# Pooled attention before two routed expert layers: q and k arrive turned, pooling in place, logits from turned x, other routing groups

## The chip, the core and the metric

The kernel runs on one core of a Trainium2 chip. TensorE multiplies into eight PSUM banks (at most 512 fp32 columns each), VectorE (DVE), ScalarE (ACT) and GpSimd (POOL) work on SBUF, the first two on PSUM as well, and SyncE (SP) issues most DMAs. Every engine runs its own instructions in order; semaphores tie them together. The metric is device time in microseconds (us) of one execution, lower is better.

## The reference

```python
k_p = k.reshape(B, H, Sp, pool, D).mean(axis=3)      # pool = 8: 576 keys become 72
v_p = v.reshape(B, H, Sp, pool, D).mean(axis=3)
scores = scale * np.matmul(q, k_p.transpose(0, 1, 3, 2))
scores = scores - np.max(scores, axis=-1, keepdims=True)
attn = np.exp(scores)
attn = attn / (np.sum(attn, axis=-1, keepdims=True) + 1e-09)
x = np.matmul(attn, v_p)           # (4, 8, 576, 64), then laid out as (2304, 512)
...
noisy_logits = x @ w_gate + np.log1p(np.exp(x @ w_noise)) * noise
top2 = np.argpartition(-noisy_logits, 2, axis=1)[:, :2]
...                                # softmax over the two, weights top2_w
h = np.maximum(x[mask] @ w1[e], 0.0)                 # 8 experts, 512 -> 1024 -> 512
out[mask] += top2_w[mask, k, None] * (h @ w2[e])
...
h = np.maximum(x @ w1b[e], 0.0)                      # 4 experts, every token
out += p[:, e:e + 1] * (h @ w2b[e])                  # p: normalised domain_probs
```

All arrays are fp32. The expert products run as three fp32r products each (high x high, high x low, low x high parts).

## The kernel before

There are 2304 tokens in 18 tiles of 128 and three stages. Stage A computes attention, logits and the routing, and scatters every token's row of x twice into `x_sorted`, a list in HBM with one section per expert. Stage B works through 128-row tiles of these lists with the expert of each, and writes `y_sorted`. Stage D gathers each token's two rows, adds them with their weights and runs the second expert layer on all tokens. The change is in stage A and at its end.

**Tiles.** Nine tiles cover two batches (`TPP`); the fifth of the nine has 64 tokens of either batch, and its scores and values are computed twice, once per batch (`parts`). Within a batch, a tile takes every fourth of 512 tokens (`token_rows`).

**Stage A, per batch.** k and v are loaded with 96 pooled keys on partitions (`kv_load`, three slots `kv`). Eight raw rows are summed in three steps of adds: the first on GpSimd (`kv_add`, L433; for batch 0 on VectorE, L1130) into `t1`, the others on VectorE (`kv_pool`, L1133 to L1151). The pooled k is turned on TensorE (`kv_turn`, L604) and copied by ScalarE (`kv_copy`) so that the head dimension lies on partitions. v is turned as well (L602), only to be multiplied by the gate and noise weights (`gate_columns`, L612): the products are extra columns of the value blocks `vbig`, `VC` = 82 columns per head, and so the logits come out of the values product. `vbig` has for every chunk of 96 keys two head blocks, one of them masked to zero (`by_order`, `v_gate`).

**Stage A, per tile.** q is loaded with tokens on partitions, turned on TensorE (`q_turn`, L545, L542) for two tiles at a time and copied and scaled by ScalarE (`q_copy`, L849). Scores are eight products with 64 contracted rows and 72 columns (L557), one per head. VectorE takes the row maximum (L1099) and subtracts it (L1102); ScalarE takes the exponential (L856); TensorE turns the result in six chunks (`e_turn`, L566); ScalarE copies it (L862); TensorE multiplies with the value blocks (`values`, L578); VectorE divides by the row sums into `x_sb` (L1117), divides the gate columns (L1119) and sums them over heads to logits (L1123).

**The loops** of TensorE, ScalarE and VectorE are written out by hand: in turn `s`, scores of tile s+1, turning of tile s, values of tile s-1. Pieces for the next batches lie at turns set by `KV_BASE`.

**Routing.** When a group of tiles (`GROUPS`) has its logits, ScalarE computes the softplus, VectorE selects the top two (`select`), TensorE counts ranks (`ranks`), VectorE computes positions (`places`), and GpSimd scatters the rows, two indirect DMAs per tile (L447). Between these GpSimd subtracts the high parts of the first expert's weights (`low_first`, L441). After the last group, VectorE computes the table of tiles, SP writes padding rows behind every list (L363) and a filler into the tail of `y_sorted` (L365), and ScalarE loads the rows of the first tile of stage B when all scatters have landed.

**Hand-over.** TensorE turns those rows (L686), ScalarE copies them (`x_hi`, L952) and VectorE takes the low part (L1321). ScalarE waits for the filler (`y_filled`) ahead of its first `x_hi`.

## Time and profile before

| | us |
|---|---|
| median of 3 runs (lowest to highest) | 1586.67 (1584.01 to 1588.85) |
| profiled execution, its own time | 1594.2 |
| its span | 1592.5 |
| TensorE busy | 1473.4 (93%) |
| TensorE weight loads | 1306.4 (82%) |
| VectorE busy | 548.7 (34%) |
| ScalarE busy | 277.2 (17%) |
| GpSimd busy | 475.5 (30%) |
| mean granted TensorE clock | 0.942 of full |

The profile is of one execution. Its views are the page (shares, 40 slices, costliest groups), busy time by windows, instructions in order of time, groups by source line, and DMA issues. Times count from the span's start. An fp32 product appears as two records and two weight loads, a transpose as one; the "x" count of a row counts records. A row of a group tells the engine's busy time, the mean duration in ns, and the idle time just before with what ended it. L numbers are lines of the kernel.

### The profile page before, as it was taken

Reading aid. Unit: us, or ns where it says so; the run is one execution under the profiler, and the core shown is the slowest. Engines: PE = TensorE matmul, PEld = TensorE weight load, DVE = VectorE, ACT = ScalarE, POOL = GpSimd, SP = SyncE. Lnnn points to the kernel's source line nnn. Section 1 sums busy time; section 2 is a strip of 40 time slices with the busy share of each in tenths; the row PEclk is TensorE's granted clock in tenths of the full one; section 3 lists DMA queues with packets and bytes.
Section 4 is the critical chain, followed back from the end, with each engine's and each line's share of the span. In section 5 each row is a group of like instructions: output and inputs, shape, how many; then the busy total and the mean of one; then the engine's idle time right before and its main releaser. Section 6 shows DMA issues by size and latency. Waiting matters only on the chain.

```text
span 1592.5 us, 22217 instructions
## 1 busy us (share of the span) xinstructions
PE 1473.4 (93%) x7376; PEld 1306.4 (82%) x7377; DVE 548.7 (34%) x1011; ACT 277.2 (17%) x538; POOL 475.5 (30%) x193
## 2 busy tenths in 40 slices
PE   4987846999999999997599999999999999999999
PEld 4886735888888888886489999999999999999998
DVE  4545362112211221121343333333333333333333
ACT  1322111222222222221351011110111101110110
POOL 2324152583572562800642220122202222022200
PEclk9776657999999999999699999999999999999999
DMA  9441045332332432511620000000000000000002
GB/s 232 124 136 71 24 151 193 120 126 92 125 119 73 144 109 81 176 42 48 178 87 27 27 3 24 26 26 26 1 25 26 26 26 0 26 26 0 0 14 106
DMA packets 60890, 115.03 MB, mean 72 GB/s; under 512 B 9744, under 2 KB 22032, under 8 KB 60688
## 3 DMA queue, kind: packets, MB, share of 16 engines
q1 hardware_dynamic: 42992, 73.57, 14.8%
q10 hardware_dynamic: 12096, 22.03, 4.0%
q0 software_dynamic: 5760, 18.88, 3.6%
q8 instruction: 26, 0.43, 0.1%
q14 instruction: 16, 0.13, 0.0%
HBM read 89.81 MB, written 28.84 MB: 75 GB/s over the span
## 4 chain that ended last, share of the span: by engine, by line
PE 50%; another core or an unknown queue 0%; issue 0%; DVE 0%; POOL 0%; DMA 0%; ACT 0%; ACTq 0%; DVEq 0%; POOLq 0%
PE banks L784 25%; PE banks L801 25%; PE banks L770 1%; POOL y_pair L517 0%; DMA y_pair<-y_sorted,y_pos_int 0%; ACT y_pair L1028 0%; DVE x2T L1378 0%; ACT x2T L1022 0%; DVE y_pair L1372 0%; DVE hD L1384 0%; DVE acc L1398 0%; ACTq L999 0%; DVEq L1398 0%; ACTq L1002 0%
## 5 line engine op out<-in xcount | busy, mean ns | idle before, releaser
L1398 DVE SCALAR_TENSOR_TENSOR acc<-banks,prob_norm,acc 128x512 f32<-128x512 f32 x270 | 201.9, 748 | 154.1 <-PE banks L801 154.1
L705 PE MATMUL banks<-expert_w,xT 128*128 (+1 forms) x960 | 231.7, 397 | 6.7 <-DVE xT L1321 6.7
L731 PE MATMUL banks<-expert_w,hT 128*128 (+1 forms) x960 | 224.4, 389 | 2.8 <-issue 2.8
L705 PEld LDWEIGHTS banks<-expert_w,xT 128*128 128x128 f32 x960 | 178.9, 190 | 44.1 <-issue 7.3
L784 PE MATMUL banks<-x2T,unit_w_even 128*128 128x384 f32 x1152 | 214.3, 340 | 0.0
L731 PEld LDWEIGHTS banks<-expert_w,hT 128*128 128x128 f32 x960 | 180.2, 188 | 40.3 <-issue 3.0
L784 PE MATMUL banks<-x2T,unit_w_odd 128*128 128x384 f32 x1152 | 208.6, 335 | 0.0
L784 PEld LDWEIGHTS banks<-x2T,unit_w_even 128*128 128x128 f32 x1152 | 205.4, 191 | 3.4
L1384 DVE SCALAR_TENSOR_TENSOR hD<-banks,hD 128x384 fp32r<-128x384 f32 x192 | 97.9, 552 | 314.0 <-ACT hD L1042 314.0
L801 PE MATMUL banks<-unit_w_even,hD 128*128 128x512 f32 x864 | 205.9, 391 | 0.0
L801 PE MATMUL banks<-unit_w_odd,hD 128*128 128x512 f32 x864 | 205.4, 391 | 0.0
L784 PEld LDWEIGHTS banks<-x2T,unit_w_odd 128*128 128x128 f32 x1152 | 202.3, 188 | 3.7
L1042 ACT ACTIVATE hD<-banks 128x384 fp32r<-128x384 f32 x192 | 84.1, 490 | 672.6 <-PE banks L784 672.6
L801 PEld LDWEIGHTS banks<-unit_w_odd,hD 128*128 128x128 f32 x864 | 161.5, 188 | 32.0
L801 PEld LDWEIGHTS banks<-unit_w_even,hD 128*128 128x128 f32 x864 | 161.2, 188 | 32.0
L493 POOL TENSOR_TENSOR expert_w<-raw_weights,zeros 128x2048 f32 x28 | 100.8, 3599 | 193.7 <-PE banks L731 173.4
L1339 DVE COPY y_rows<-banks 128x512 f32<-128x512 f32 x40 | 27.7, 692 | 333.9 <-PE banks L731 333.9
L496 POOL TENSOR_TENSOR expert_w<-raw_weights,expert_w 128x2048 f32 x28 | 129.0, 4608 | 5.4 <-POOL expert_w L493 5.4
L473 POOL TENSOR_TENSOR unit_w_odd<-raw_weights,zeros 128x2048 fp32r<-128x2048 f32 x8 | 28.8, 3602 | 290.0 <-PE banks L801 290.0
L473 POOL TENSOR_TENSOR unit_w_even<-raw_weights,zeros 128x2048 fp32r<-128x2048 f32 x8 | 28.8, 3600 | 278.7 <-PE banks L801 278.7
L970 ACT CAST hT<-banks 128x512 fp32r<-128x512 f32 x80 | 43.1, 591 | 205.2 <-PE banks L714 205.2
L961 ACT ACTIVATE h_rows<-banks 128x512 f32<-128x512 f32 x80 | 43.6, 598 | 178.4 <-PE banks L705 178.4
(154 smaller groups left out, 1031.6 us busy)
## 6 DMA issues: line engine op xcount, KB each, us to landing
raw_weights<-in_w SPq DMA_DIRECT2D x32, 1024.0 KB, 5.3
x_rows<-x_sorted ACTq DMA_DIRECT2D x44, 256.0 KB, 2.6
y_sorted<-y_rows ACTq DMA_DIRECT2D x40, 256.0 KB, 2.0
...
kv_raw<-in_k SPq DMA_DIRECT2D x4, 1152.0 KB, 9.4
kv_raw<-in_v SPq DMA_DIRECT2D x4, 1152.0 KB, 14.4
...
```

The lines of the kernel that those rows point to most:

```text
L473: pool.tensor_tensor(dst[:, 0, :], src, zeros[:, 0:1].to_broadcast([P, 2048]), ALU.add).then_inc(split_no, 1)
L493: pool.tensor_tensor(hi, src, zeros[:, 0:1].to_broadcast([P, 2048]), ALU.add).then_inc(split_no, 1)
L496: pool.tensor_tensor(lo, src, hi.bitcast(F32), ALU.subtract).then_inc(raw_used[r % 2], 1)
L705: mm = pe.matmul(bank[n][:, :], xT[:, u % 2, st, c, :], wall[:, bass.ds(slot, 1), 0, mv, FF * c + 512 * n:FF * c + 512 * n + 512], start=( ...
L731: mm = pe.matmul(bank[5 + u % 2][:, :], hT[:, u % 2, st, c, :], wall[:, bass.ds(slot, 1), 1, mv, D * c:D * c + D], start=(t == 0), stop=(t ...
L784: mm = pe.matmul(bank[2 * (par % 2) + m][:, 0:TOK], w[:, st, UF * c + P * m:UF * c + P * m + P], x2T[:, mv, c, TOK * par:TOK * par + TOK], ...
L801: mm = pe.matmul(bank[4 + t][:, :], hD[:, par % 2, st, c, P * t:P * t + P], w[:, mv, 1024 + D * c:1024 + D * c + D], start=(n == 0), stop= ...
L961: r = act.activation(h_sb[:, 512 * n:512 * n + 512], bank[n][:, :], ACT.Relu)
L970: c = act.copy(hT[:, u % 2, 0, 4 * n:4 * n + 4, :], bank[2 + n][:, :].rearrange("p (c r) -> p c r", c=4))
L1042: r = act.activation(hD[:, par % 2, 0, m, :], bank[2 * (par % 2) + m][:, 0:TOK], ACT.Relu)
L1384: d = dve.scalar_tensor_tensor(out=hD[:, par % 2, 1, m, :], in0=bank[2 * (par % 2) + m][:, 0:TOK], scalar=0.0, in1=hD[:, par % 2, 0, m, :] ...
L1398: dve.scalar_tensor_tensor(out=acc[:, tt, :], in0=bank[4 + t][:, :], scalar=probn[:, tt, bass.ds(e, 1)], in1=acc[:, tt, :], op0=ALU.mult, ...
```

## The change

The arrays are laid out on the host otherwise (no arithmetic): q and k with two heads' 64 dimensions on 128 partitions, k with the eight pooled rows apart by 72 columns; v with 96 pooled keys on partitions; gates, noise and probabilities with tokens or dimensions on partitions, in one DMA each. All four batches of q have a place of their own.

- q is used as it arrives; the scale moves into the exponential. `q_turn`, `q_copy` and the 64-token rest loads are gone.
- k and v are pooled in place in their load slot. k's last add writes straight into `kT_blocks`, which holds for a pair of heads a block-diagonal pair of 72 columns (zeros elsewhere, from one memset). Scores are four products with 128 contracted rows and 144 columns. `kv_turn` and `kv_copy` are gone.
- v's sum is spread into the masked blocks by six ScalarE activations per batch (`v_block`). `VC` is 66 instead of 82; `gate_columns` and `v_gate` are gone.
- Logits: the finished x of a tile is turned on TensorE (`x_turn_a`, four transposes), copied by ScalarE (`x_copy`) and multiplied by the gate weights (`logits`, four products with 16 columns), then copied (`logit_copy`). This is two turns later than the tile's exponentials, and `select` and `places` come one turn later after a group's end.
- Groups are 4, 4, 4, 3, 2, 1 tiles instead of 5, 4, 4, 3, 2.
- A tile is 128 tokens in a row; the output is stored in the same way.
- The filler of `y_sorted` and the first two of four pieces of expert 1 are loaded ahead of the padding rows; the wait for the filler stands behind stage B.

```diff
 PAIR = 2 * SEQ
 TPP = PAIR // P
-VC = HD + 2 * EXPERTS + 2
+VC = HD + 2
 SCALE = 1.0 / (POOL * HD ** 0.5)
 KD = D // P
 KF = FF // P
 CAP = N + P
 UNROLL_B = 4
 XS = 8
-GROUPS = ((0, 5), (5, 9), (9, 13), (13, 16), (16, 18))
+GROUPS = ((0, 4), (4, 8), (8, 12), (12, 15), (15, 17), (17, 18))
...
+        q_sb = sb("qT", [P, 2, HEADS // 2, PAIR], F32, a_sc)
+        kv = sb("kv_raw", [P, 3, CHUNKS * POOL * HD], F32, a_sc)
+        vp = sb("v_pooled", [QR, CHUNKS, HD], F32, a_sc)
+        kT = sb("kT_blocks", [P, 2, HEADS // 2, 2, KEYS], F32, a_sc)
...
+            sp.dma_start(noise_sb[:, :, :], noise.rearrange("p (s e) -> p s e", s=NT)).then_inc(noise_in, 16)
+            q_load(2)
+            kv_load(2, 0)
             load_raw(0, 0, 0, None)
+            q_load(3)
+            kv_load(2, 1)
             load_raw(1, 0, 1, None)
             kv_load(3, 0)
             kv_load(3, 1)
             load_raw(2, 0, 2, 1)
             load_raw(3, 0, 3, 1)
+            sp.dma_start(prob[:, :, :], probs.rearrange("p (s e) -> p s e", s=NT)).then_inc(prob_in, 16)
+            sp.dma_start(y_sorted[SURE_TILES * P:TILES_B * P, :],
+                         w1[0].rearrange("a (b d) -> (a b) d", d=D)).then_inc(y_filled, 16)
+            load_raw(4, 1, 0, 2)
+            load_raw(5, 1, 1, 2)
             sp.wait_ge(pad_ok, 1)
             for e in range(EXPERTS):
                 row = sp.value_load(pad_row[0:1, e:e + 1], min_val=0, max_val=EXPERTS * CAP - P)
                 sp.dma_start(x_sorted[bass.ds(row, P), :], w1[0, 0:P // 2, :].rearrange("a (b d) -> (a b) d", d=D)
                              ).then_inc(pads_out if e else pad_out, 16)
+            load_raw(6, 1, 2, 3)
+            load_raw(7, 1, 3, 3)
+            with sp.Fori(2, EXPERTS) as e:
                 for r in range(4):
                     load_raw(4 * e + r, e, r, 2 * e + r // 2)
             for u in range(2):
@@ -381,13 +318,11 @@
                     sp.dma_start(raw[:, slot, 1024:2048].rearrange("p (c f) -> p c f", c=UK),
                                  w2b[bass.ds(e, 1), bass.ds(f, UF), :].rearrange("a (c p) f -> p (a c) f", p=P)
                                  ).then_inc(raw_in[slot], 16)
...
             def kv_add(b, what):
                 i = 2 * b + what
                 pool.wait_ge(kv_in[i % 3], 16 * (i // 3 + 1))
-                pool.wait_ge(kv_sum4, i)
-                pool.tensor_tensor(t1[:, :, :], kv[:, i % 3, :, 0:256], kv[:, i % 3, :, 256:512], ALU.add
+                if what:
+                    a = kv[0:QR, i % 3, :].rearrange("p (c x) -> p c x", c=CHUNKS)
+                else:
+                    a = kv[:, i % 3, 0:4 * SEQ].rearrange("p (c x) -> p c x", c=4)
+                half = a.shape[2] // 2
+                pool.tensor_tensor(a[:, :, 0:half], a[:, :, 0:half], a[:, :, half:2 * half], ALU.add
                                    ).then_inc(kv_sum2, 1)
             def low_first(r):
@@ -448,21 +387,23 @@
                             x_sorted[:, :], bass.IndirectOffsetOnAxis(ap=pos_i[:, t, kk:kk + 1], axis=0),
                             x_sb[:, t % XS, :], None).then_inc(xs_out[t % XS], 16)
+            kv_add(0, 1)
             kv_add(1, 0)
             kv_add(1, 1)
+            kv_add(2, 0)
             low_first(0)
-            kv_add(2, 0)
             kv_add(2, 1)
             scatter(0)
             kv_add(3, 0)
+            kv_add(3, 1)
             low_first(1)
-            kv_add(3, 1)
             scatter(1)
             low_first(2)
+            low_first(3)
             scatter(2)
-            low_first(3)
             scatter(3)
...
+                pair, r = divmod(s, TPP)
+                for _lo, _hi, batch in parts(s):
+                    pe.wait_ge(q_in[batch], 16)
+                pe.wait_ge(kv_ok, 2 * b + 1)
                 if kno > 0:
                     pe.wait_ge(sub_ok, kno)
-                for h in range(HEADS):
-                    mm = pe.matmul(bank[1 + h // 4][:, KEYS * (h % 4):KEYS * (h % 4) + KEYS], qT[rows, h, :],
-                                   kT[rows, b % 2, KEYS * h:KEYS * h + KEYS], start=True, stop=True)
+                for m in range(HEADS // 2):
+                    mm = pe.matmul(bank[1 + m // 2][:, 144 * (m % 2):144 * (m % 2) + 144],
+                                   q_sb[:, pair, m, P * r:P * r + P],
+                                   kT[:, b % 2, m, :, :].rearrange("p a k -> p (a k)"), start=True, stop=True)
                 mm.then_inc(sc_ps, 1)
...
+            def x_turn_a(s):
+                pe.wait_ge(x_ok, part_no(s + 1))
+                if s > 0:
+                    pe.wait_ge(lg_ok, s)
+                for c in range(KD):
+                    mm = pe.transpose(bank[0][:, P * c:P * c + P], x_sb[:, s % XS, P * c:P * c + P], ident[:, :])
+                mm.then_inc(aT_ps, 1)
+            def logits(s):
+                if s == 0:
+                    pe.wait_ge(wg_in, 16)
+                pe.wait_ge(aT_done, s + 1)
+                for c in range(KD):
+                    mm = pe.matmul(bank[0][:, 0:2 * EXPERTS], aT[:, c, :], wg[:, c, :], start=(c == 0), stop=(c == KD - 1))
+                mm.then_inc(lg_ps, 1)
...
+            for s in range(NT + 2):
                 if s + 1 < NT:
                     scores(s + 1, 0)
                 if s < NT:
                     e_turn(s)
+                if s + 1 < NT and len(parts(s + 1)) > 1:
                     scores(s + 1, 1)
+                if s >= 2:
+                    x_turn_a(s - 2)
+                if 1 <= s <= NT:
+                    for half in range(len(parts(s - 1))):
+                        values(s - 1, half)
+                if s >= 2:
+                    logits(s - 2)
...
+            def v_block(b):
+                act.wait_ge(kv_ok, 2 * b + 2)
+                if b >= 2:
+                    act.wait_ge(x_ps, part_no(4, 1) if b == 2 else part_no(TPP))
+                for c3 in range(3):
+                    for o in range(2):
+                        c = act.activation(vbig[:, b % 2, c3::3, o, 0:HD], vp[:, c3::3, :], ACT.Copy,
+                                           scale=mkv8[:, c3, o:o + 1])
+                c.then_inc(v_blocks, 1)
+            def x_copy(s):
+                act.wait_ge(aT_ps, s + 1)
+                if s > 0:
+                    act.wait_ge(lg_ps, s)
+                act.copy(aT[:, :, :], bank[0][:, :].rearrange("p (c r) -> p c r", c=KD)).then_inc(aT_done, 1)
+            def logit_copy(s):
+                act.wait_ge(lg_ps, s + 1)
+                act.copy(lg[:, s, :], bank[0][:, 0:2 * EXPERTS]).then_inc(lg_ok, 1)
...
+            hi = iter(range(4))
+            for s in range(NT + 2):
+                if s < NT:
+                    e_copy(s)
+                if s >= 2:
+                    x_copy(s - 2)
                 if s + 1 < NT:
                     for half in range(len(parts(s + 1))):
                         exps(s + 1, half)
+                if s in V_BLOCKS_AT:
+                    v_block(V_BLOCKS_AT[s])
+                if s >= 2:
+                    logit_copy(s - 2)
                 for g, (first, end) in enumerate(GROUPS[:-1]):
                     if s == end + 1:
                         softplus(g)
+                    if s == end + 3:
                         second_exp(g)
+                if s in (4, 8, 10, 12):
+                    high_first(next(hi))
             for g, (first, end) in enumerate(GROUPS[:-1]):
...
-            act.wait_ge(y_filled, 16)
             x_hi(0, 0)
...
             act.wait_ge(wts_ok, len(GROUPS))
+            act.wait_ge(y_filled, 16)
...
             def kv_pool(b, what):
                 i = 2 * b + what
+                if what:
+                    a = kv[0:QR, i % 3, :].rearrange("p (c x) -> p c x", c=CHUNKS)
+                else:
+                    a = kv[:, i % 3, 0:4 * SEQ].rearrange("p (c x) -> p c x", c=4)
+                half = a.shape[2] // 2
+                if i == 0:
+                    dve.wait_ge(kv_in[0], 16)
+                    then(dve.tensor_tensor(a[:, :, 0:half], a[:, :, 0:half], a[:, :, half:2 * half], ALU.add))
+                else:
+                    dve.wait_ge(kv_sum2, i)
+                half //= 2
+                dve.tensor_tensor(a[:, :, 0:half], a[:, :, 0:half], a[:, :, half:2 * half], ALU.add
+                                  ).then_inc(kv_sum4, 1)
                 dve.wait_ge(kv_sum4, i + 1)
+                half //= 2
                 if what:
+                    if b:
+                        dve.wait_ge(v_blocks, b)
+                    dve.tensor_tensor(vp[:, :, :], a[:, :, 0:half], a[:, :, half:2 * half], ALU.add).then_inc(kv_ok, 1)
+                else:
                     if b >= 2:
+                        dve.wait_ge(sc_ps, part_no(4, 1) if b == 2 else part_no(TPP))
+                    dve.tensor_tensor(kT[0:HD, b % 2, :, 0, :], a[0:HD, :, 0:half], a[0:HD, :, half:2 * half], ALU.add)
...
+            for s in range(NT + 2):
                 if s + 1 < NT:
                     for half in range(len(parts(s + 1))):
                         max_subtract(s + 1, half)
                 if s == 0:
+                    kv_pool(0, 1)
+                if 1 <= s <= NT:
                     for half in range(len(parts(s - 1))):
                         post(s - 1, half)
+                if s in K_AT:
+                    kv_pool(K_AT[s], 0)
+                if s in V_AT and s > 0:
+                    kv_pool(V_AT[s], 1)
                 for g, (first, end) in enumerate(GROUPS[:-1]):
+                    if s == end + 2:
                         select(g)
+                    if s == end + 3:
                         places(g)
                         pair_weights(g)
...
+    q = q.reshape(BATCH, 4, 2, SEQ, HD).transpose(0, 2, 4, 1, 3).reshape(BATCH, P, 4 * SEQ)
+    k = k.reshape(BATCH, 4, 2, KEYS, POOL, HD).transpose(0, 2, 5, 1, 4, 3).reshape(BATCH, P, 4 * SEQ)
+    v = v.reshape(BATCH, CHUNKS, QR, POOL * HD).transpose(0, 2, 1, 3).reshape(BATCH, QR, CHUNKS * POOL * HD)
```

GpSimd's instructions from its first add on, in stage A. Before (`expert_w` rows are `low_first`, DMA rows the scatters of a group):

```order
L433 TENSOR_TENSOR kv_sum<-kv_raw 96x1536 x2
L441 TENSOR_TENSOR expert_w<-raw_weights,expert_w 128x2048
L433 TENSOR_TENSOR kv_sum<-kv_raw 96x1536 x2
L447 DMA x_sorted<-x_sb,pos_int 19456x512 x10
L433 TENSOR_TENSOR kv_sum<-kv_raw 96x1536
L441 TENSOR_TENSOR expert_w<-raw_weights,expert_w 128x2048
L433 TENSOR_TENSOR kv_sum<-kv_raw 96x1536
L447 DMA x_sorted<-x_sb,pos_int 19456x512 x8
L441 TENSOR_TENSOR expert_w<-raw_weights,expert_w 128x2048
L447 DMA x_sorted<-x_sb,pos_int 19456x512 x8
L441 TENSOR_TENSOR expert_w<-raw_weights,expert_w 128x2048
```

And now:

```order
L372 TENSOR_TENSOR kv_raw<-kv_raw 96x6x256
L372 TENSOR_TENSOR kv_raw<-kv_raw 128x4x288
L372 TENSOR_TENSOR kv_raw<-kv_raw 96x6x256
L372 TENSOR_TENSOR kv_raw<-kv_raw 128x4x288
L380 TENSOR_TENSOR expert_w<-raw_weights,expert_w 128x2048
L372 TENSOR_TENSOR kv_raw<-kv_raw 96x6x256
L386 DMA x_sorted<-x_sb,pos_int 19456x512 x8
L372 TENSOR_TENSOR kv_raw<-kv_raw 128x4x288
L372 TENSOR_TENSOR kv_raw<-kv_raw 96x6x256
L380 TENSOR_TENSOR expert_w<-raw_weights,expert_w 128x2048
L386 DMA x_sorted<-x_sb,pos_int 19456x512 x8
L380 TENSOR_TENSOR expert_w<-raw_weights,expert_w 128x2048 x2
```

The first add of v of batch 0 is now GpSimd's; the adds of batch 2 stand on both sides of the first weight pass, the two adds of batch 3 and the second weight pass are in a row, and so are the third and the fourth.

TensorE in the turns around tile 6 of stage A, from the scores of a tile on. Before (`kT,qT` are scores, `exp_scores` the turned exponentials, `v_blocks` values, `q_sb` and `kv_pooled` turns of q and k or v):

```order
L557 MATMUL banks<-kT,qT 128x72 x8
L566 MATMUL banks<-ident,exp_scores 96x128 x6
L578 MATMUL banks<-v_blocks,expT 128x164 x6
L604 MATMUL banks<-ident,kv_pooled 128x96 x3
L557 MATMUL banks<-kT,qT 128x72 x8
L545 MATMUL banks<-ident,q_sb 128x128 x4
L566 MATMUL banks<-ident,exp_scores 96x128 x6
L578 MATMUL banks<-v_blocks,expT 128x164 x6
L545 MATMUL banks<-ident,q_sb 128x128 x4
L602 MATMUL banks<-ident,kv_pooled 64x96 x3
```

And now, one turn and the first row of a group's ranks:

```order
L481 MATMUL banks<-kT_blocks,qT 128x144 x4
L491 MATMUL banks<-ident,exp_scores 96x128 x6
L513 MATMUL banks<-ident,x_sb 128x128 x4
L503 MATMUL banks<-v_blocks,expT 128x132 x6
L521 MATMUL banks<-gate_w,x_sbT 128x16 x4
L531 MATMUL banks<-mask_b,upper 128x32
```

The turns of q, k and v between the pieces are gone; four transposes of x stand ahead of the values and four narrow products behind them, in every turn.

## Rows read from the trace of the kernel before

**Rows 1.** The page: TensorE's granted clock in 40 slices, tenths of full.

```profile
PEclk9776657999999999999699999999999999999999
```

**Rows 2.** Windows: us, each engine's busy us (count), PEclk, DMA share, GB/s.

```profile
0.87:42.18 41.31, 21.46 (x100) 18.97 (x101) 17.49 (x19) 7.10 (x12) 10.47 (x20) 1.00 1.06 239
42.18:218.00 175.82, 143.59 (x761) 134.52 (x760) 85.17 (x228) 46.92 (x78) 58.13 (x34) 0.68 0.28 89
218.00:252.30 34.30, 1.82 (x13) 1.20 (x13) 18.16 (x95) 1.43 (x5) 10.11 (x11) 0.50 0.71 236
252.30:1592.50 1340.20, 1306.54 (x6504) 1151.75 (x6504) 427.84 (x672) 221.75 (x442) 396.60 (x124) 0.99 0.18 61
```

**Rows 3.** Timeline of the start: start us, us, instruction, [idle before <-releaser].

```profile
8.48 1.75 DVE L1130 TENSOR_TENSOR kv_sum<-kv_raw 96x1536 f32<-96x1536 f32 x1 [4.20 <-DMA kv_raw<-in_k]
...
11.66 1.09 PE L545 MATMUL banks<-ident,q_sb 128*128 128x128 f32 x4 [11.66 <-DMA q_sb<-in_q]
...
42.18 3.42 PE L578 MATMUL banks<-v_blocks,expT 96*128 96x164 f32 x12
```

**Rows 4.** DMA issues: KB each, median us from issue to landing.

```profile
kv_raw<-in_v SPq DMA_DIRECT2D x4, 1152.0 KB, 14.4
```

**Rows 5.** Timeline: an attention tile's pieces on TensorE, at half and full clock.

```profile
63.22 3.68 PE L557 MATMUL banks<-kT,qT 64*128 64x72 f32 x16 [0.21 <-ACT qT L849]
...
78.43 1.49 PE L566 MATMUL banks<-ident,exp_scores 128*96 128x128 f32 x6
...
79.71 3.43 PE L578 MATMUL banks<-v_blocks,expT 96*128 96x164 f32 x12
...
51.79 2.00 PE L557 MATMUL banks<-kT,qT 64*128 64x72 f32 x16 [0.43 <-ACT qT L849]
...
48.17 0.82 PE L566 MATMUL banks<-ident,exp_scores 128*96 128x128 f32 x6
...
48.83 1.84 PE L578 MATMUL banks<-v_blocks,expT 96*128 96x164 f32 x12
```

**Rows 6.** Windows of the tiles, the last two with TensorE alone.

```profile
65.00:70.00 5.00, 5.00 (x22) 4.82 (x22) 1.51 (x2) 1.75 (x3) 4.56 (x2) 0.50 0.00 0
...
100.00:105.00 5.00, 2.40 (x20) 2.19 (x18) 4.76 (x27) 1.06 (x3) 0.00 (x0) 1.00 0.04 14
...
96.50:97.00 0.50, 0.50 (x6) 0.90 1.15 262
...
106.50:107.00 0.50, 0.50 (x9) 0.84 0.00 0
```

**Rows 7.** Groups by line, 40 to 218 us: busy us, mean ns | idle before.

```profile
L1099 DVE TENSOR_REDUCE row_max<-banks 128x8 f32<-128x576 f32 (+1 forms) x18 | 13.6, 755 | 38.5 <-PE banks L557 31.7 <-remote 6.8
...
L1117 DVE TENSOR_TENSOR x_sb<-banks,row_inv 128x512 f32<-128x512 f32 (+1 forms) x19 | 13.1, 691 | 0.9 <-DVE row_inv L1114 0.2
...
L433 POOL TENSOR_TENSOR kv_sum<-kv_raw 96x1536 f32<-96x1536 f32 x4 | 15.1, 3783 | 2.1 <-DVE kv_sum L1133 2.1
...
L545 PE MATMUL banks<-ident,q_sb 128*128 128x128 f32 x48 | 11.1, 373 | 7.1 <-ACT qT L849 7.1
```

**Rows 8.** Timeline, 123 to 131 us: VectorE beside GpSimd.

```profile
123.83 4.50 POOL L441 TENSOR_TENSOR expert_w<-raw_weights,expert_w 128x2048 fp32r<-128x2048 f32 x1
...
123.92 5.24 DVE L1133 TENSOR_TENSOR kv_sum<-kv_sum 96x768 f32<-96x768 f32 x1 [7.89 <-POOL kv_sum L433]
...
129.19 0.95 DVE L1151 TENSOR_TENSOR kv_pooled<-kv_sum 96x768 f32<-96x768 f32 x1
...
130.67 0.71 PE L604 MATMUL banks<-ident,kv_pooled 96*128 96x96 f32 x3 [6.34 <-DVE v_blocks L1161]
```

**Rows 9.** Timeline of the hand-over to the expert tiles.

```profile
234.53 0.96 POOL L447 DMA_INDIRECT x_sorted<-x_sb,pos_int  x1 [0.30 <-issue]
...
244.46 1.12 PE L686 MATMUL banks<-ident,x_rows 128*128 128x128 f32 x4 [18.59 <-DMA x_rows<-x_sorted]
...
250.84 0.59 ACT L952 CAST xT<-banks 128x512 fp32r<-128x512 f32 x1 [26.58 <-DMA y_sorted<-in_w]
```

361 lines of the change are left out of this document (75 added, 286 removed).

## The prediction

> **What bounds the kernel now.** I read the page first: TensorE's granted clock is near full in the first of 40 slices (39.8 us each) and from the eighth on but for one, and between 0.5 and 0.8 in the six between [rows 1]. Then busy time by stretch [rows 2]. The span falls into four: the start, 41.3 us, until the first values product; the attention tiles, 175.8 us, with TensorE busy 143.6 and a mean clock of 0.68; a hand-over of 34.3 us in which TensorE does 1.8 us of work; and 1340.2 us of expert work at clock 0.99, busy 1306.5. The change touches the first three only. In the last, tiles of 128 rows are computed from sorted lists whose lengths don't depend on how tokens are numbered, so I count it as unchanged.
>
> The timeline of the start [rows 3] shows where 42 us go: pooling k on VectorE at 8.48, turning q at 11.66, first values product at 42.18. The pieces of an attention tile at both clocks stand in [rows 5]: at half clock scores 3.68 us, transposes of the exponentials 1.49, values 3.43; at full clock 2.00, 0.82, 1.84. So a tile costs TensorE 8.6 or 4.7 us, and to that come the turns of q, k, v and the gate columns. VectorE needs per tile 0.76 us for the maximum, as much for the subtraction of as many elements, 0.69 for the scaling and some 0.5 of small pieces, 2.7 in all, and was busy 85.2 of 175.8 us [rows 2, 7]. So TensorE bounds these tiles, at the clock it is given. The view by windows [rows 6] has five microseconds in which TensorE was busy throughout at clock 0.50: the clock is the largest unknown here.
>
> **Term 1, the start.** Now k needs no transposes and q none. k lands as before (8.48), then four adds: the first has 1152 columns where 1536 took 1.75 us, so 1.3; the second half of that, and two of 288 columns each at about 0.4; 3.0 with gaps, done at 11.5. q landed at 11.66 and carries an eighth more bytes: 12.0. Scores(0), at half clock (below) 2.1: 14.1; maximum and subtraction 1.55: 15.7; the same for tile 1: 19.3. v landed within 14.4 us of an issue that ended at 2.4, so by 16.8 [rows 3, 4]. GpSimd's first add takes 3.8 [rows 7], until 20.7; VectorE's other two adds 1.4, until 22.2; the six small ScalarE activations which spread v into blocks aren't in the trace. By their 128 columns they lie below the 0.69 us of the exponentials' 576 columns and above nothing at all; I take 0.28 each, 1.7: values(0) starts at 24 to 25 instead of 42.18. Gain 17. If every load lands 3 us later or VectorE's adds are blocked by the next GpSimd add (below), 12; if larger packets bring k and v 3 us sooner, 20.
>
> **Term 2, the tiles.** What goes: the turns of q, k and v, the gate columns, and half of the scores' instructions. What comes: four transposes and four products with 16 moving columns per tile. Per piece:
> Scores are 8 records instead of 16, with 144 columns. They lie between scores' 0.230 us each at half clock (72 columns, evidently set by the weight load) and values' 0.286 (164 columns): 1.84 to 2.3, I take 2.1. At full clock between 0.125 and 0.153: 1.0 to 1.2, 1.1. Values are 12 records of 132 columns instead of 164, between the same two rows: 2.8 to 3.4, I take 2.9, near the weight load; at full clock 1.6. Four transposes of x at the rate of the six: 1.0 and 0.55. Logits, 8 records bound by weight loads as the 72-column scores: 1.85 and 1.0. Transposes of the exponentials stay at 1.5 and 0.82.
> The sum per tile is 9.35 us at half clock and 5.1 at full. Seventeen tiles, two of them with a second scores and values (5.0 or 2.7 each), and 1.5 us of ranks make 171 us at half and 94 at full clock. That is less per tile than the other parts suggest: with q's turns (four transposes per tile and a few more, 1.1 at half clock) and k, v, gates and second parts (estimated 1.6) the old tile was some 11.3 at half clock.
>
> How much of the time runs at full clock? The mean of 0.68 means 0.36 of the old stretch. In [rows 6] the clock was 1.00 from 100 to 105 while TensorE worked 2.40 of 5 us, and fell between 106.5 and 107, behind that pause; it rose at about 96.5, at the end of an unbroken values block behind transposes. From 65 to 70 TensorE was busy throughout and stayed at half. What stood in the stream there and not before the rise were many 72-column scores, which wait for weights. The new stream has wide scores, transposes and wide values in one piece of 7.5 us between narrow logits, and no more waits for q's copies, 7.1 us [rows 7]. So I take 0.65 of TensorE's busy time at full clock, with ends at 0.1 and 0.9. Work is then 1/(0.65/94 + 0.35/171) = 111.5 us against 143.6. At 0.36 it is 132, at 0.9 98, at 0.1 159.
>
> Idle time of TensorE in the stretch is 175.8 - 143.6 = 32.2 us. 7.1 of it were waits for q's copies; with the copies of k and v and VectorE's two pieces on gate columns, behind which the next values waited, I take 16. Against that stands a new cost. The timeline [rows 8] shows a VectorE add with two SBUF operands that took 5.24 us where the next one, with as many elements, took 0.95: it began 0.09 after a GpSimd pass of 4.50 us and ended 0.83 after that pass; TensorE then stood still for 6.34 us. The changed GpSimd order puts kv_add(3,0), kv_add(3,1) and low_first(1) in one row with no wait on VectorE between them, and low_first(2) and (3) in one row too, just where VectorE pools batch 3 and selects. Batch 2 meets low_first(0) and kv_add(2,1). VectorE has slack of 5.1 - 2.7 = 2.4 us per tile at full clock and 6.6 at half. I count six meetings whose remaining cost is 2 us on average, 12 us: idle 28. Bounds: 18 when they fall apart, 42 when each add waits for a whole pass.
> The sum for the stretch is 111.5 + 28 = 139.5 us, gain 36.
>
> The Trainium skill, "SBUF — State Buffer", section "SBUF: two separate sides", says that VectorE and GpSimd share a port pair under an exclusive lock held for a whole instruction, also for a VectorE op with two SBUF inputs. The trace agrees, 5.24 us against 0.95. By that rule, and taking all of GpSimd's eleven passes in the stage as blocking, up to 42 us would be lost; by the row alone it is a loss only where the two meet without slack.
>
> **Term 3, the hand-over.** From the last values product (218.0) to the first expert product it took 34.3 us. Two things change. ScalarE's copy at 250.84 waited for the filler of y_sorted; TensorE's transposes before it were done at 245.6 [rows 9], and the wait is moved behind the expert stage, so 5.1 us go; what is late next is the copy and the subtraction (1.3 us), which follow as before. On the other side 12 scatters instead of 10 stand behind the last but two groups' positions, at 0.96 + 0.30 us each [rows 9]: +2.5, of which about 1 is won back because four-tile groups are done earlier. Net -3.5, between 0 and -6. The expert-1 weights are loaded earlier; TensorE didn't wait for them before, so nothing.
>
> **Sum.** 17 + 36 + 3.5 = 56.5 us. The profiled execution took 1594.2 (span 1592.5 and 1.7 around it), so 1537.7 for it; it was 7.5 above the median of 1586.67, from which the same gain leaves 1530.
>
> **Rivals.**
> A, the clock stays up. Speaks for it: the unbroken wide stream. Against: every stall of VectorE interrupts it. Work 98, idle 22 (less slack, but fewer drops): stretch 120, gain 17 + 56 + 4 = 77, time 1510.
> B, the clock stays down, as from 60 to 80 us before though TensorE was busy. Share 0.1: work 159, slack of 6.6 us hides nearly all meetings, idle 15: 174, gain 17 + 2 + 3 = 22, time 1565. That the Trainium skill, "TensorE: Matmul & The Clock Gate", section "Part 4: PE-mode transpose", says transposes don't count as work for the clock would speak for B, since ten of the new tile's pieces are transposes. In the trace the clock rose behind transposes and values, but no row separates them.
> C, slower: the lock chains. The in-place adds let GpSimd run ahead, each of VectorE's 17 pooling adds and the selections meets a pass, TensorE's pauses keep the clock at half. Place: tiles 5 to 15. Work 171, idle from the full 42 plus 10 left: 223, and the start wins only 12: 223 - 175.8 - 12 - 3 = 32 slower, 1619; it decides from a stretch of about 196 us up. Against it: at half clock the slack hides a good part, and GpSimd's passes in the stage sum to 42 us (four v adds at 3.8, three k adds at 2.9, four weight passes at 4.5 [rows 7, 8]).
> D, the loads bound it: in the first 41 us the DMA engines were busy 1.06 of 1 at 239 GB/s [rows 2]. The last v is needed at tile 13; 16 MB at that rate are there by 70 us. Only tiles 0 to 4 can wait, some 8 us: 1538, inside the forecast's range.
>
> **Chances.** Forecast (share 0.4 to 0.8) 0.60, A 0.18, B 0.15, C 0.04, D 0.03. The likeliest gives 1530. Low end: between A and the forecast's edge with idle 18, 1505. High end: share 0.3 and idle 38, work 136, gain 19, short of B's 1565: I set 1562. Faster by over 0.3% (4.8 us, about what a measurement of this kernel can tell) holds for all but C and a remnant of B: 0.94, within 0.02, slower 0.04.
>
> **What would show it.** First values product at 24 to 28 us; if at 33 or later, term 1 is wrong. Scores(s) of 8 records near 1.1 us at full clock, logits near 1.0. The stretch from first to last values product 125 to 160 us with PEclk about 0.8; a mean near 0.55 is B, near 0.95 A. Additions of k and v on VectorE of 3 to 5 us beside GpSimd passes, followed by a pause of TensorE: six such; seventeen is C. The first expert product about 31 us after the last values product, and a last stretch within 3 us of 1340. A shift in that last stretch would make the whole reading wrong.

## The result, and the profile after

| | before | changed |
|---|---|---|
| median, us (lowest to highest, runs) | 1587.36 (1584.01 to 1588.85, 4) | 1522.56 (1521.30 to 1525.04, 4) |
| profiled execution, span | 1592.5 | 1523.3 |
| mean granted TensorE clock | 0.942 | 0.961 |

The ratio is 0.9597, 95% interval [0.9577, 0.9616]: 64.8 us by the medians against 56.5 forecast, 1522.6 us against 1530, inside the range. Its granted clock by slices answers to [rows 1]: before, it was low from the second slice to the seventh; now it is low from the second to the fifth.

```profile
PEclk8778599999999999996999999999999999999999
```

The windows of the changed kernel, cut at the same events as [rows 2] (us from the span's start, length, busy time of PE, PEld, DVE, ACT, POOL with their instructions, granted clock, DMA share, GB/s):

```profile
0.88:24.07 23.19, 8.43 (x36) 7.44 (x37) 11.85 (x17) 5.34 (x11) 9.34 (x19) 0.97 0.98 307
24.07:151.72 127.65, 100.04 (x685) 97.72 (x685) 77.61 (x200) 50.42 (x101) 56.77 (x33) 0.81 0.50 172
151.72:184.47 32.75, 6.16 (x35) 5.08 (x34) 17.96 (x94) 2.63 (x11) 11.59 (x12) 0.50 0.60 189
184.47:1523.30 1338.83, 1304.91 (x6504) 1150.01 (x6504) 428.01 (x672) 221.17 (x442) 397.36 (x124) 0.99 0.18 60
```

The start is 18.1 us shorter, the tiles 48.2, the hand-over 1.5 and the expert work 1.4. That makes 69.2 between the two profiled executions, 4.4 more than between the medians: the one of before (1594.2) lay 6.8 us over its median, the one of the changed kernel (1525.04) 2.5. In the tiles TensorE works 43.6 us less and idles 27.6 instead of 32.2. By the groups of rows in that stretch, the exponentials' transposes, the same work before and now, fell from 21.2 to 16.6 us, which is the clock alone. Scores fell from 50.9 to 27.9 and values from 56.4 to 37.3. The turns of x and the logits take 30.8 us where the turns of q, k and v and the gate columns took 25.6: in the tiles the part that replaces the turns saves TensorE nothing. How much of the higher clock comes from the new form is not shown; of these parts, runs take back only the form of the scores (e4) and the groups (e6). The timeline of the start (start us, us, instruction, idle before and who ended it) answers to [rows 3]:

```profile
6.21 1.36 DVE L1019 TENSOR_TENSOR kv_raw<-kv_raw 128x1152 f32<-128x1152 f32 x1 [1.06 <-DMA kv_raw<-in_k]
9.90 2.26 PE L481 MATMUL banks<-kT_blocks,qT 128*128 128x144 f32 x8 [9.90 <-DMA qT<-in_q]
14.62 6.01 POOL L372 TENSOR_TENSOR kv_raw<-kv_raw 96x1536 f32<-96x1536 f32 x2 [9.96 <-DMA kv_raw<-in_v]
18.08 3.36 DVE L1023 TENSOR_TENSOR kv_raw<-kv_raw 96x768 f32<-96x768 f32 x1 [0.35 <-POOL kv_raw L372]
24.07 2.98 PE L503 MATMUL banks<-v_blocks,expT 96*128 96x132 f32 x12 [3.57 <-ACT v_blocks L757]
```

k and q landed some 2 us sooner than I took; the start as a whole moved 307 GB/s against 239, which goes with it but was not tested. And VectorE's addition of v lost 2.4 us beside GpSimd's second pass.

The tile's pieces at full clock, which answer to [rows 5]: values, logits, scores, transposes of the exponentials and of x, and the next tile's values.

```profile
60.83 1.52 PE L503 MATMUL banks<-v_blocks,expT 96*128 96x132 f32 x12
62.18 0.96 PE L521 MATMUL banks<-gate_w,x_sbT 128*128 128x16 f32 x8
64.94 1.22 PE L481 MATMUL banks<-kT_blocks,qT 128*128 128x144 f32 x8 [1.80 <-DVE exp_scores L992]
66.00 0.82 PE L491 MATMUL banks<-ident,exp_scores 128*96 128x128 f32 x6
66.65 0.60 PE L513 MATMUL banks<-ident,x_sb 128*128 128x128 f32 x4
67.09 1.52 PE L503 MATMUL banks<-v_blocks,expT 96*128 96x132 f32 x12
```

VectorE beside GpSimd at 83 to 97 us, as [rows 8]:

```profile
83.20 6.01 POOL L372 TENSOR_TENSOR kv_raw<-kv_raw 128x1152 f32<-128x1152 f32 x2
85.87 8.44 DVE L1023 TENSOR_TENSOR kv_raw<-kv_raw 128x576 f32<-128x576 f32 x1
89.17 4.51 POOL L380 TENSOR_TENSOR expert_w<-raw_weights,expert_w 128x2048 fp32r<-128x2048 f32 x1
```

An addition that takes 0.75 us alone lasted through the rest of two adds and a whole weight pass. The hand-over, as [rows 9]:

```profile
172.57 10.40 ACTq L825 DMA_DIRECT2D x_rows<-x_sorted  x4
176.80 1.11 PE L580 MATMUL banks<-ident,x_rows 128*128 128x128 f32 x4 [15.60 <-DMA x_rows<-x_sorted]
183.01 0.59 ACT L841 CAST xT<-banks 128x512 fp32r<-128x512 f32 x1 [23.33 <-issue]
```

ScalarE no longer waits for the filler, yet its copy starts 5.1 us after the end of the transposes (5.3 before [rows 9]): until 182.97 it was issuing the four loads of `x_rows`, three of which wait for the seven other padding rows.

And something that the prediction doesn't have: waits that the profile puts down to "remote", nothing that it knows, on VectorE and ScalarE at once, each time beside a run of scatters.

```profile
84.68 0.17 DVE L1003 TENSOR_SCALAR row_sums<-banks 128x8 f32<-128x8 f32 x1 [4.22 <-remote]
144.79 0.17 DVE L1003 TENSOR_SCALAR row_sums<-banks 128x8 f32<-128x8 f32 x1 [5.73 <-remote]
147.67 0.17 ACT L769 COPY logits<-banks 128x16 f32<-128x16 f32 x1 [6.57 <-remote]
```

### The profile page after: what moved, and what is told of

Read it like the earlier page. It is cut to its first block, busy times and chain, and to the rows that moved or that the text cites. A ratio compares the mean times of both kernels' runs of the same rounds, so it can differ in the third digit from the quotient of the medians.

```text
span 1523.3 us, 21891 instructions
## 1 busy us (share of the span) xinstructions
PE 1419.5 (93%) x7257; PEld 1260.3 (83%) x7258; DVE 535.4 (35%) x982; ACT 279.6 (18%) x565; POOL 475.3 (31%) x193
## 4 chain that ended last, share of the span: by engine, by line
PE 53%; POOL 1%; issue 1%; DMA 0%; DVE 0%; ACT 0%; ACTq 0%; DVEq 0%; POOLq 0%
PE banks L678 26%; PE banks L695 26%; POOL y_pair L458 1%; PE banks L664 0%; DMA y_pair<-y_sorted,y_pos_int 0%; DVE x2T L1250 0%; DVE y_pair L1244 0%; DVE acc L1270 0%; ACT y_pair L916 0%; ACT x2T L910 0%; ACTq L888 0%; DVEq L1270 0%; ACTq L891 0%; DVEq L1269 0%; DVEq L1243 0%
```

## The experiments

"Changed" is the changed kernel's four runs, 1521.3 to 1525.0. Ratios are to the kernel before. The tiles' stretch of one and the same code differs with the clock it is granted: 127.65 us at 0.81 in the changed kernel, 120.62 at 0.86 in e1 and 122.53 at 0.84 in e7, whose tiles are identical. So of a single profile's stretch some 7 us are chance, and I go by the medians for sizes and by the traces for places.

**e1: the loads behind the first copy.**

```
             x_load(0, 0)
-            act.wait_ge(pads_out, ...); act.wait_ge(rows_ok, 1); x_load(0, 1..3)
...
             x_hi(0, 0)
+            act.wait_ge(pads_out, ...); act.wait_ge(rows_ok, 1); x_load(0, 1..3)
             relu(0, 0)
```

> The changed kernel with ScalarE's loads of x_rows 1 to 3, and their wait for the seven other pad rows, put behind its first copy of xT. Theory (the 5.1 us that the moved wait for the filler should have given were taken by these loads): ScalarE's first copy starts about 0.2 us after TensorE's transposes (177.9) instead of at 183.01, the first expert product at about 179.5 instead of 184.47, and the whole is 4 to 5 us shorter than the changed kernel, 0.3%. Rival (the pads' and loads' traffic is the limit, the copy just waits with it): the second tile's rows come too late behind the first product, and less than 2 us are gained.

Measured 1516.06 us (1512.42 to 1519.54, 6 runs), 0.9558 [0.9523, 0.9593]: every run below every run of the changed kernel, 6.5 us between the medians. The trace of e1:

```profile
168.34 1.12 PE L580 MATMUL banks<-ident,x_rows 128*128 128x128 f32 x4 [14.40 <-DMA x_rows<-x_sorted]
169.50 0.59 ACT L837 CAST xT<-banks 128x512 fp32r<-128x512 f32 x1 [17.07 <-PE banks L580]
170.95 7.83 PE L599 MATMUL banks<-expert_w,xT 128*128 128x512 f32 x24 [1.49 <-DVE xT L1193]
173.99 2.45 ACTq L825 DMA_DIRECT2D x_rows<-x_sorted  x3
```

The copy starts with the end of the transposes, and the hand-over is 26.49 us instead of 32.75. The 5.1 us that I had given to the filler's wait were to be had, at the wait that stood next in the queue.

**e2: that part alone, in the kernel before.** The filler's DMA is issued behind `by_tokens(prob, ...)`, and `act.wait_ge(y_filled, 16)` stands behind the expert stage.

> The kernel before, with one part of the change alone: the filler of y_sorted is issued ahead of the pad rows, and ScalarE's wait for it stands behind the expert stage. My prediction gave this 5.1 us. Theory now: in the kernel before the loads of x_rows ended on ScalarE's queue at 247.18, 1.6 us after the transposes and 3.66 us before the copy at 250.84; so about 3.5 us are to be had (ratio 0.998), if the loads' issue is not made longer by the filler's traffic ahead of the pads. Rival: the loads' issue stretches from 7.0 to 10.4 us as in the changed kernel, and the gain is within 0.5 us.

1581.21 (12 runs) against 1584.21, 0.9986 [0.9958, 1.0013]: not to be told from nothing. The loads are issued in 8.19 us instead of 7.01:

```profile
226.94 8.19 ACTq L936 DMA_DIRECT2D x_rows<-x_sorted  x4
236.63 7.58 PE L705 MATMUL banks<-expert_w,xT 128*128 128x512 f32 x24 [5.08 <-DVE xT L1321]
```

The hand-over became 32.85 us from 34.30 [rows 2], and the wait before the first product 5.08 from 6.72. The medians' 3.0 us can't be counted on, nor excluded.

**e3: GpSimd held back.**

```
             def kv_add(b, what):
+                if i >= 2: pool.wait_ge(kv_ok, i)
...
-            low_first(0); kv_add(2, 1); scatter(0)
+            kv_add(2, 1); pool.wait_ge(kv_ok, 6); low_first(0); scatter(0)
...
+            pool.wait_ge(kv_ok, 8)
             low_first(1)
```

> The changed kernel with GpSimd held back: each of its additions of k or v waits until VectorE has done its additions on the one before, and the weight passes 0 and 1 wait for the sixth and the eighth. So no pooling addition of VectorE meets a GpSimd pass. Theory (meetings cost what my prediction gave them, 2 us each): VectorE's additions of 8.44, 3.36, 3.04 us shrink to about 0.95, TensorE's wait of 4.47 us at 97 goes and the start shortens by 2.4 us; 8 to 12 us shorter than the changed kernel (ratio to it 0.993), with a granted clock above 0.81 in the tiles. Rival (the meetings fall into slack, and holding GpSimd back puts its additions on the chain): within 2 us of the changed kernel.

1520.89 (1519.06 to 1524.22), 0.9586 [0.9551, 0.962]. The rival's size. Its reason is only half right: the pooling additions took 0.75 and 0.95 us and the first values product came at 21.54 us instead of 24.07, but weight pass 0 now met the first selection, and pass 1 the second in the same way (4.50 us at 90.88):

```profile
57.57 4.51 POOL L382 TENSOR_TENSOR expert_w<-raw_weights,expert_w 128x2048 fp32r<-128x2048 f32 x1 [2.25 <-DVE v_pooled L1034]
57.63 4.50 DVE L1050 TENSOR_TENSOR noisy_logits<-noisy_logits,logits 128x32 f32<-128x32 f32 x1
63.75 0.21 PE L535 MATMUL banks<-mask_b,upper 128*128 128x32 bf16 x1 [3.75 <-DVE mask_b L1063]
```

An addition of 32 columns, 0.19 us alone, waited until the pass was over.

**e4: the scores by head.** Eight products `q_sb[:, pair, m, ...]` by `kT[:, b % 2, m, a, :]` (72 columns) in place of four of 144.

> The changed kernel with the scores' products split by head: eight products of 72 columns in place of four of 144, same stationary operand width. Everything else as changed. Theory of my prediction: 72-column products are set by the weight load, so scores cost 2.0 us at full clock instead of 1.23 and 3.7 instead of 2.26 at half; 20 scores in the stage, so 15 us more at full and 29 at half, by a share of 0.6 at full clock 21 us more work, of which the idle time takes little: ratio to the changed kernel 1.012, the clock about as it was. Rival 1 (narrow products keep the clock down, as I argued from the stretch of 65 to 70 us): the mean clock of the tiles falls from 0.81 to 0.7 or less, and the whole is 35 us longer. Rival 2 (VectorE's chain sets the tiles, not TensorE's work): under 8 us longer.

1538.16 (1529.08 to 1542.1, 4 runs), 0.9676 [0.9627, 0.9725], 15.6 us above the changed kernel by the medians, 12.5 by the ratios.

```profile
38.66 3.66 PE L482 MATMUL banks<-kT_blocks,qT 128*128 128x72 f32 x16 [3.38 <-DVE exp_scores L993]
113.17 1.98 PE L482 MATMUL banks<-kT_blocks,qT 128*128 128x72 f32 x16 [1.06 <-DVE exp_scores L993]
25.18:166.25 141.07, 120.50 (x822) 118.04 (x821) 78.32 (x201) 50.97 (x101) 56.72 (x33) 0.77 0.44 155
```

The pieces cost what the theory gave them (2.0 and 3.7 us). TensorE worked 20.5 us more than in the changed kernel's trace and idled 20.6 us instead of 27.6: a third of the added work went into waits. So the form of the scores carries 12 to 16 us of the tiles' gain, which is 48 in the profiled pair and some 44 if the medians' 64.8 are taken less the other three stretches. The clock is 0.77, below the 0.81 to 0.86 of the same tiles with wide scores, far from rival 1's 0.7. In its fastest run the mean clock was 0.966 instead of 0.957 and the time 9 us less.

**e5: the stalls, by instruction number.** 16 tiny VectorE and 8 tiny ScalarE instructions ahead of the first tile.

> The changed kernel with 16 more tiny VectorE instructions and 8 more tiny ScalarE ones at the start, where both wait for k. It tells what the simultaneous stalls of VectorE and ScalarE at 80, 114 and 140 us are (waits put down to nothing the profile knows: VectorE 4.2, 1.8 and 5.7 us, at its instructions 101, 152 and 201; ScalarE 2.3, 3.3, 6.6 at its 60, 86, 112). Theory (each engine has to fetch code at fixed places of its stream, and the fetch waits behind GpSimd's eight or twelve scatters that fly then): the VectorE stalls stay at its instructions 98 to 101, 150, 201, which now come 16 instructions earlier in the work, before the scatters start, and shrink below 1 us; TensorE's waits of 3.3, 1.5 and 5.8 us go; 6 to 10 us shorter than the changed kernel (ratio to it 0.995). Rival (whatever the engines do, the scatters themselves hold them): the stalls stay beside the scatters, at instruction numbers 16 and 8 higher, and the time is within 2 us of the changed kernel.

1521.17 (1519.83 to 1522.42), 0.9574 [0.9548, 0.9599]: the rival. The stalls come at VectorE's instructions 115, 168 and 217, 14 to 16 numbers on, still beside the scatters:

```profile
77.37 0.96 POOL L386 DMA_INDIRECT x_sorted<-x_sb,pos_int  x1 [0.30 <-issue]
79.74 0.17 DVE L1008 TENSOR_SCALAR row_sums<-banks 128x8 f32<-128x8 f32 x1 [5.45 <-remote]
79.83 0.17 ACT L769 COPY logits<-banks 128x16 f32<-128x16 f32 x1 [3.92 <-remote]
```

The scatter at 77.37 is the last of eight in a row. My theory of code fetched at fixed places fell for these two engines; TensorE's own stream, which both wait for, was not shifted here, but e4 had shifted it and kept the stalls (6.2 us on VectorE at 87.25).

**e6: the old groups.** `GROUPS = ((0, 5), (5, 9), (9, 13), (13, 16), (16, 18))`.

> The changed kernel with the routing groups of before: tiles 0 to 4, 5 to 8, 9 to 12, 13 to 15 and 16 to 17 in place of the six. Theory of my prediction: the last group's positions come as late, 4 scatters stand behind them instead of 2 and 10 behind the last but two groups instead of 12; the hand-over changes by -2.5 + 1 us or, if the last positions set it, by +2.5: within 3 us of the changed kernel. Rival (the smaller last groups are what shortened the hand-over): the hand-over grows by 5 us or more beyond its 32.75.

1530.84 (1529.7 to 1531.38), 0.9637 [0.9611, 0.9663], 8.3 us above the changed kernel, every run above.

```profile
148.23:184.38 36.15, 4.93 (x32) 4.00 (x32) 17.65 (x93) 2.18 (x8) 14.02 (x15) 0.55 0.58 195
184.38:1528.40 1344.02, 1305.14 (x6504) 1150.08 (x6504) 432.21 (x672) 221.18 (x442) 396.82 (x124) 0.99 0.18 59
```

The hand-over is 3.4 us longer, near the 2.5 of the theory's second case. Another 3 to 5 us are in the last stretch, where TensorE waited 16.5 us for `x2T` instead of 12.3. That stretch is 1338.6 to 1341.3 us in every other run built on the changed kernel, so 1344.0 stands out; but the waits for `x2T` differ from run to run (10.6 to 14.9 us in e1, e8, e9 and e12), so what in the old groups does it I can't say. I had counted the new groups as a cost of 1.5 us; they are a gain of 3 to 8.

**e7: TensorE kept busy where it waits.** e1 with products of `ident` by four times `ident` into bank 6, six before the first scores, twelve behind the counts.

> The kernel e1 (x_rows loads behind the first copy) with products whose result nobody reads, 512 columns each, in TensorE's two idle stretches: six before the first scores, twelve behind the counts in the hand-over. Theory (TensorE's granted clock follows what it did just before): the first scores take 1.2 us instead of 2.3 and the tiles' first pieces run at full clock; the first expert product takes 5.8 us instead of 7.8; 3 to 6 us shorter than e1. Rival (the clock falls again in the wait between the transposes and the first product, and the extra products end too late): no gain, or 2 to 5 us longer than e1.

1515.61 (1514.42 to 1517.52), 0.9543 [0.9517, 0.9569], the same as e1.

```profile
9.73 1.22 PE L488 MATMUL banks<-kT_blocks,qT 128*128 128x144 f32 x8 [0.39 <-DMA qT<-in_q]
167.00:169.00 2.00, 0.59 (x2) 0.00 (x0) 1.69 (x10) 0.00 (x0) 0.00 (x0) 1.00 0.99 340
171.00:173.00 2.00, 0.98 (x2) 0.84 (x3) 1.69 (x6) 0.14 (x1) 0.00 (x0) 0.50 0.85 246
172.02 8.01 PE L607 MATMUL banks<-expert_w,xT 128*128 128x512 f32 x24 [1.49 <-DVE xT L1201]
```

The first scores ran at full clock, 1.22 instead of 2.26 us, which gave nothing (the tile waits for v). In the hand-over the clock was full and fell to 0.50 in the waits of 2.1 and 1.5 us ahead of the first expert product.

**e8: GpSimd's work in another order.** On e1; `kv_add` waits for `kv_ok` as in e3 for k(1), v(1), k(2) only:

```
-            low_first(0); kv_add(2, 1); scatter(0)
-            kv_add(3, 0); kv_add(3, 1); low_first(1)
+            kv_add(2, 1); kv_add(3, 0); low_first(0); scatter(0)
+            kv_add(3, 1); pool.wait_ge(kv_ok, 7); low_first(1)
```

> The kernel e1 with GpSimd's work in an order that keeps it off VectorE's two-SBUF-input additions without putting it on the chain: the additions of k(1), v(1) and k(2) wait for VectorE's work on the tensor before; v(2) and k(3) are added at once, ahead of weight pass 0; v(3) is added behind the first scatters; weight pass 1 starts when k(3) is pooled. Theory (in e3 the blocked additions were gone, but two weight passes blocked the selections, 4.5 us each, instead): VectorE's 3.36, 3.0 and 8.4 us additions are 1.0 us, no selection is blocked, TensorE's waits for exp_scores fall from 12 to 5 us; 5 to 8 us shorter than e1 (ratio to before about 0.951). Rival (what is lost beside GpSimd is lost to the stalls in the scatters whatever the order): within 2 us of e1.

1508.74 (1506.27 to 1511.88), 0.9495 [0.9465, 0.9524]: every run below every run of e1, 7.3 us between the medians, the size that the theory has. No selection is blocked, the start keeps its 2.3 us (21.51 against 23.84 in e1), and the addition of 8.4 us is gone; the longest of the pooling is now k(2)'s last, which met weight pass 0:

```profile
52.15 4.67 DVE L1037 TENSOR_TENSOR kT_blocks<-kv_raw 64x288 f32<-64x288 f32 x1
21.51:140.97 119.46, 93.28 (x685) 90.14 (x685) 73.72 (x200) 50.26 (x101) 58.13 (x34) 0.86 0.55 189
```

The theory's place is not borne out: TensorE's waits for `exp_scores` in the tiles are 11.0 us against 12.3 in e1, not 5, and the stretch is 119.46 against 120.62. The two traces lie only 3.8 us apart, 2.3 of them in the start. So the order is worth 7.3 us by the medians, and the traces place about half of that.

**e9: e8 with the products of e7**, fourteen in the hand-over and one more between the transposes and the first expert product.

> The kernel e8 with the extra products of e7, fourteen in the hand-over instead of twelve, and one more between the first x_rows transposes and the first expert product. In e7 TensorE's clock was still full from 160 to 169 us and was 0.50 again when the first expert product began, 2.1 us and 1.5 us of waits later; that product took 8.0 us. Theory: with these waits filled it stays at full clock and the first product takes 5.8 us, 1.5 to 2.5 us shorter than e8. Rival: the clock falls in spite of it, no gain.

1506.56 (1504.99 to 1508.17), 0.9482 [0.9454, 0.951]: 2.2 us below e8, with intervals that overlap. The place is clear in its trace, a first expert product of 5.73 us instead of 7.66 in e8 and 7.83 in e1:

```profile
166.03 5.73 PE L610 MATMUL banks<-expert_w,xT 128*128 128x512 f32 x24 [0.63 <-DVE xT L1205]
```

**e10: the scatters paced.** On e8: `if g < 2: pool.wait_ge(x_ps, part_no(t + 6) + 1)` ahead of each tile's pair.

> The kernel e8 with the first sixteen scatters paced: each tile's pair waits for the values of the tile six further on, so that they fly two at a time over four tiles instead of eight in 10 us. It tells what holds VectorE and ScalarE at 80 and 114 us. Theory (a solid run of scatters holds them until it ends, as the stalls stayed beside the scatters when both streams were shifted): the waits put down to nothing known shrink from 2 to 5 us to below 1 us beside the first two groups, and stay beside the third; 3 to 5 us shorter than e8. Rival (the stalls belong to a place in the work, the ninth or tenth tile): they stay, and the time is that of e8.

1514.57 (1512.01 to 1516.82), 0.9535 [0.9506, 0.9564], 5.8 us above e8. Yet the stalls did what the theory says: none beside the 16 paced scatters, where e8 has 5.0 and 3.1 us on VectorE; the one beside the third, unpaced group (130.44 to 140.27) stayed. The longest new wait of TensorE, 8.66 us, stands behind v(3)'s addition, now late, and then blocked:

```profile
141.90 0.17 DVE L1008 TENSOR_SCALAR row_sums<-banks 128x8 f32<-128x8 f32 x1 [6.11 <-remote]
85.03 5.23 DVE L1028 TENSOR_TENSOR kv_raw<-kv_raw 96x768 f32<-96x768 f32 x1 [4.83 <-POOL kv_raw L374]
92.81 0.21 PE L536 MATMUL banks<-mask_b,upper 128*128 128x32 bf16 x1 [8.66 <-DVE mask_b L1064]
```

**e11: all of it, three groups paced.**

> The kernel e9 with the scatters of the first three groups paced, one tile's pair for each tile of values, and the fault of e10 mended: v(3) is added between the pairs of tiles 1 and 2, and weight pass 1 waits for the second selection. Theory: the stalls beside the scatters (TensorE's waits of 3.5, 1.4, 1.3 and 4.4 us in e9) go without the 8.7 us that e10 lost behind the late v(3) addition; the tiles take 108 to 112 us instead of 117.5 and the whole 5 to 9 us less than e9 (ratio to before about 0.944). Rival: with the pairs spread out, something else of GpSimd's comes too late, or the last scatters end later, and the time is within 2 us of e9.

1507.95 (1505.76 to 1508.62), 0.9507 [0.9484, 0.953]: the rival. No wait of either engine in the tiles is put down to "remote" any more, but TensorE idles there as long, 24.3 us against 24.2 in e9. In the stalls' place weight passes meet the third selection, and in the hand-over, begun 2.5 us earlier, VectorE is still at its tile table when the first expert rows ask for their low part:

```profile
112.51 7.50 DVE L1060 TENSOR_TENSOR noisy_logits<-noisy_logits,noise_sb 128x32 f32<-128x32 f32 x1
121.86 0.21 PE L544 MATMUL banks<-mask_b,upper 128*128 128x32 bf16 x1 [5.43 <-DVE mask_b L1074]
164.98 2.47 PE L613 MATMUL banks<-expert_w,xT 128*128 128x512 f32 x5 [3.39 <-DVE xT L1208]
```

**e12: weight passes between the pairs.** On e11: passes 1 and 2 ahead of the pairs of tiles 5 and 6, pass 0 behind `kv_ok` 5, pass 3 behind `mask_ok` 3.

> The kernel e11 with the weight passes placed where VectorE has no addition of two SBUF inputs: pass 0 when k(2) is pooled, passes 1 and 2 between the scatter pairs of tiles 4 to 6, pass 3 behind the third selection, and ScalarE's copy for pass 3 one tile later. In e11 the stalls beside the scatters were gone, but a weight pass blocked VectorE's multiplication of the third selection for 7.5 us, its addition of totals for 4.4 and a k addition for 5.0, and TensorE waited 5.4, 5.6 and 3.7 us there. Theory: these waits shrink below 2 us each, the tiles take 104 to 110 us instead of 115.5, and the whole is 5 to 9 us shorter than e9 (1506.56), ratio to before about 0.945. Rival: the tiles are now held by VectorE's own chain between exponentials and scores, or the earlier end is lost in the hand-over where VectorE's tile table is late; within 2 us of e9.

1508.55 (1505.57 to 1511.89), 0.9517 [0.949, 0.9545]: the rival again, and TensorE idles 24.5 us in the tiles. Tile 13 takes the slot of `x_sb` that tile 5 leaves. Tile 5's scatters were issued at 97.86 and 99.15, between passes 1 and 2, even a little earlier than in e11 (99.96 and 101.23), where tile 13 found the slot free; here it was free only at 111.44. What held them behind pass 2 is not shown:

```profile
111.44 0.68 DVE L1025 TENSOR_TENSOR x_sb<-banks,row_inv 64x512 f32<-64x512 f32 x1 [9.28 <-DMA x_sorted<-x_sb,pos_int]
112.26 2.98 PE L519 MATMUL banks<-v_blocks,expT 96*128 96x132 f32 x12 [10.53 <-DVE x_sb L1025]
```

The best by the medians is e9, 16 us below the changed kernel; e8, e11 and e12 lie 14 to 15 below it and can't be told from e9.

## Why the prediction was right, step by step

**Start: right, 18.1 us against 17, with some luck.** Its parts erred both ways: loads 2 us sooner, and 2.4 us lost on the v addition beside GpSimd's next pass, which the prediction has only in its low bound. e3 and e8 took that back.

**Tiles: the mechanism right, the size short.** 127.65 us against 139.5, and 120.62 and 122.53 in e1 and e7 with the same tiles. The idle time came out as summed, 27.6 against 28, but not for the reasons given (below). The work is 100.0 against 111.5. The share at full clock is not what was off: a mean of 0.81 is 0.62 of the time, and I took 0.65 of the busy time. The step that failed is the sum per tile, 5.1 us at full clock. Scores, transposes of the exponentials and of x, values and logits measure 1.22, 0.82, 0.60, 1.52 and 0.96, 5.1 together, so each piece was sized within 0.12. But from the values at 60.83 to those at 67.09 there are 6.26 us, of which 1.80 are a wait: a tile takes 4.46. The rows overlap, each piece starting 0.16 to 0.17 us before the last one's record ends, and a sum of durations counts that twice. 0.66 us by 17 tiles is 11 us, about the gap. It also means that the work alone does not tell the forecast from rival A, which asked for 98 us: the clock does. Part of the measured gain is chance in the old stretch: before, 175.8 us at clock 0.68 in the profiled execution, 163.1 at 0.74 in e2 with the same tiles.

**The meetings.** Six at 2 us each were forecast. There are four blocked pooling additions in the tiles (1.57, 1.83, 3.04, 8.44 us) and one at the start, and the run of kv_add(3,0), kv_add(3,1) and low_first(1) that the prediction named is the largest. Behind the last two TensorE waited 1.80 and 4.47 us. Whether a meeting costs 2 us on average is not shown: e8's order gave 7.3 us by the medians, of which its trace places 2.3 in the start and 1.2 in the tiles. The rule of the Trainium skill, "SBUF — State Buffer", section "SBUF: two separate sides", that the port pair is held for a whole instruction agrees with these rows: the length of the block was GpSimd's, whatever VectorE's size.

**The scatters, a wait misread.** TensorE's waits of 3.3, 1.5 and 5.8 us, 10.5 of the 27.6, stood beside the scatters, a cost that the prediction doesn't have. The rows of before show it: [rows 7] has 6.8 us put down to "remote", and this is where it stands, just behind eight scatters issued from 152.33 to 162.17:

```profile
163.00 0.76 DVE L1099 TENSOR_REDUCE row_max<-banks 64x8 f32<-64x576 f32 x1 [6.84 <-remote]
165.95 1.12 PE L545 MATMUL banks<-ident,q_sb 128*128 128x128 f32 x4 [4.67 <-ACT qT L849]
```

ScalarE's copy of q, for which TensorE waits here, ran at 165.30, behind an exponential that had waited 7.14 us for this same VectorE subtraction. So 4.67 of the 7.1 us that the prediction credits to the end of q's copies came from this stall, which stayed. The idle sum was right by luck: a credit too large stood against a cost unseen.

**Hand-over: the failed step is "the wait is moved, so 5.1 us go; what is late next is the copy and the subtraction".** It gave 1.5 us in all, against 3.5. Late next was ScalarE's own queue. ScalarE issues three loads that wait for the pads ahead of this copy. In the kernel before they were issued by 247.2, only 3.7 us ahead of the copy at 250.84 [rows 9]:

```profile
240.17 7.01 ACTq L936 DMA_DIRECT2D x_rows<-x_sorted  x4
```

e1 shows it: moving them gave 6.5 us. The groups were mis-signed, a gain (e6) and not a cost.

**Last stretch: right**, 1338.83 against 1340.20.

**The rivals.** A, B and C asked for a mean clock of 0.95, 0.55 and less; it was 0.81. D: TensorE waited for no load in the tiles.
